# The next tile's exponential ahead of the turned unit's high parts, in clustered attention with two MLPs

**Profiler page.** How to read it: one execution, slowest core, us unless ns; L and a number is a source line. 1 busy time by engine, 2 the same in 40 slices (tenths; PEclk the granted TensorE clock), 3 DMA queues, 4 the chain that set the end, 5 groups by cost and what they waited for, 6 DMA issues and landing times.

```text
span 803.4 us, 12600 instructions
## 1 busy us (share of the span) xinstructions
PE 776.0 (97%) x3945; PEld 659.4 (82%) x3945; DVE 460.7 (57%) x849; ACT 331.7 (41%) x621; POOL 396.2 (49%) x323
## 2 busy tenths in 40 slices
PE   6899999999899999998999899999999999999997
PEld 5789898898788887887888788887888888888885
DVE  3488888889688456454444544455444444444442
ACT  2487878887688522342333433331111211121111
POOL 2535675666497075534454444435544454454451
PEclk9999999999999999999999999999999999999999
DMA  7176776768662423232323223233233433224311
GB/s 203 44 180 153 180 184 144 187 164 242 161 152 59 136 79 96 88 105 79 105 79 104 92 91 102 81 105 104 82 102 105 134 102 104 90 94 157 97 34 53
DMA packets 53244, 93.46 MB, mean 116 GB/s; under 512 B 9680, under 2 KB 16336, under 8 KB 53200
## 3 DMA queue, kind: packets, MB, share of 16 engines
q1 hardware_dynamic: 52944, 92.32, 40.6%
q10 hardware_dynamic: 256, 0.59, 0.3%
HBM read 64.52 MB, written 4.77 MB: 86 GB/s over the span
## 4 chain that ended last, share of the span: by engine, by line
PE 87%; ACT 3%; issue 3%; DMA 2%; SPq 2%; DVE 2%; POOL 1%; ACTq 0%; DVEq 0%; POOLq 0%
PE pt_ps L962 23%; PE s_ps L943 11%; PE s_ps L944 11%; PE s_ps L945 11%; PE o_ps L962 8%; PE pt_ps L912 8%; PE o_ps L930 6%; PE s_ps L896 4%; PE s_ps L898 3%; PE s_ps L867 2%; ACT probs L593 2%; DMA oh_dram<-oh_rows 1%; ACT tops_t L577 1%; DMA ka<-oh_dram 1%; POOL w_out_lo L545 1%
## 5 line engine op out<-in xcount | busy, mean ns | idle before, releaser
L544 POOL TENSOR_TENSOR w_in_lo<-w_in_raw,w_in_hi 128x512 fp32r<-128x512 f32 x92 | 118.5, 1288 | 285.2 <-DVE w_out_hi L771 285.2
L943 PE MATMUL s_ps<-x_hi,w_in_hi 128*128 128x512 f32 (+1 forms) x384 | 150.8, 393 | 6.3 <-POOL w_out_lo L545 4.7
L944 PE MATMUL s_ps<-x_lo,w_in_hi 128*128 128x512 f32 (+1 forms) x384 | 150.1, 391 | 0.0
L945 PE MATMUL s_ps<-x_hi,w_in_lo 128*128 128x512 f32 (+1 forms) x384 | 150.0, 391 | 0.0
L655 ACT ACTIVATE act_b<-s_ps,three 128x512 f32<-128x512 f32 x48 | 33.1, 689 | 216.0 <-PE s_ps L945 216.0
L545 POOL TENSOR_TENSOR w_out_lo<-w_out_raw,w_out_hi 128x512 fp32r<-128x512 f32 x92 | 119.2, 1296 | 0.0
L755 DVE TENSOR_TENSOR p_lo<-pt_ps,p_hi 128x512 fp32r<-128x512 f32 x144 | 97.0, 682 | 23.8 <-ACT p_hi L602 22.5
L823 DVE SCALAR_TENSOR_TENSOR hid_f<-act_b,s_ps 128x512 f32<-128x512 f32 x48 | 33.0, 688 | 133.6 <-ACT act_b L655 133.6
L821 DVE SCALAR_TENSOR_TENSOR hid_f<-s_ps,act_b 128x512 f32<-128x512 f32 x48 | 33.2, 692 | 130.2 <-ACT act_b L650 130.2
L602 ACT ACTIVATE p_hi<-pt_ps 128x512 fp32r<-128x512 f32 x144 | 85.8, 597 | 51.6 <-PE pt_ps L912 51.5
L749 DVE TENSOR_REDUCE neg_max<-s_ps 128x1 f32<-128x768 f32 x96 | 91.1, 949 | 8.0 <-PE s_ps L898 8.0
(11 more groups left out here) (114 smaller groups left out, 1393.7 us busy)
## 6 DMA issues: line engine op xcount, KB each, us to landing
w_in_raw<-in_w_in SPq DMA_DIRECT2D x96, 256.0 KB, 2.6
w_out_raw<-in_w_out SPq DMA_DIRECT2D x96, 256.0 KB, 2.8
qk_raw<-in_qk SPq DMA_DIRECT2D x16, 384.0 KB, 3.5
v_raw<-in_v SPq DMA_DIRECT2D x16, 192.0 KB, 3.9
qa<-qk_hi SPq DMA_DIRECT2D x16, 192.0 KB, 3.2
qb<-qk_hi SPq DMA_DIRECT2D x16, 192.0 KB, 3.5
inv_all<-inv_dram SPq DMA_DIRECT2D x16, 192.0 KB, 3.7
o_low<-o_sb SPq DMA_DIRECT2D x16, 192.0 KB, 2.9
```

The costliest lines, as they stand in the source:

```text
L544: pool.tensor_tensor(w_in_lo[:, s], w_in_raw[:, s], w_in_hi[:, s].bitcast(f32), ALU.subtract).then_inc(wl_ready, 1)
L943: pe.matmul(h_ps[j], w_in_hi[:, j, d], hi, start=d == 0, stop=False)
L944: pe.matmul(h_ps[j], w_in_hi[:, j, d], lo, start=False, stop=False)
L945: last = pe.matmul(h_ps[j], w_in_lo[:, j, d], hi, start=False, stop=d == DT - 1)
```

**Timings so far.**

| | before |
|---|---|
| median of 3 runs | 804.1 us (803.25 to 804.88) |
| the profiled execution's own time | 805.12 us |
| its span | 803.4 us |
| granted TensorE clock | 0.995 |
| TensorE busy | 776.0 us (97%) |
| VectorE busy | 460.7 us (57%) |
| ACT busy | 331.7 us (41%) |
| exponentials (L593) | 96, 898 ns each |
| high parts (L602) | 144, 597 ns each |
| low parts (L755) | 144, 682 ns each |
| row maxima (L749) | 96, 949 ns each |

**Task.**

```python
q_assign = np.argmax(np.einsum('bhsd,hcd->bhsc', q_n, c_n), axis=-1)
k_assign = np.argmax(np.einsum('bhsd,hcd->bhsc', k_n, c_n), axis=-1)
mask = q_assign[:, :, :, None] == k_assign[:, :, None, :]
scores = np.where(mask, scale * np.matmul(q, k.transpose(0, 1, 3, 2)), -1000000000.0)
attn = np.exp(scores - np.max(scores, axis=-1, keepdims=True))
attn = attn / (np.sum(attn, axis=-1, keepdims=True) + 1e-09)
x = np.matmul(attn, v)           # then to [1536, 512]
h = x @ w_in;  g = np.maximum(h, 0.0) + np.log1p(np.exp(-np.abs(h)));  x = g @ w_out
h = x @ w_in2; g = h * np.clip(h + 3.0, 0.0, 6.0) / 6.0;               y = g @ w_out2
```

**Modification.** In each pair of tiles ACT takes the exponential of tile g+1 (with the small copies that go with it in the first and third pair of a head) before the high parts of the pair's first unit, instead of after them. Nothing else moves.

```diff
                     g, u = NT * n + 2 * q, 3 * q
                     if q == 0 and n:
                         o_copy(n - 1, 0)
-                    high(n, u)
                     if q == 0 and n and n + 1 < NH:
                         exps(g + 1, extra=lambda: q_rows(n + 1))
                     elif q == 2 and n + 2 < NH:
                         exps(g + 1, extra=lambda: tops_copy(n + 2))
                     else:
                         exps(g + 1)
+                    high(n, u)
                     if q == 1 and n:
                         o_copy(n - 1, 1)
                     high(n, u + 1)
```

**Effect.** Slower: a run takes 1.7% more time than it did.

The kernel takes 817.83 us after the change (816.66 to 818.86) against 803.68 before: 1.0173 of the time, 95% interval 1.0155 to 1.0191, or 14.2 us slower. That is clear of the spread of the runs, and under 2%. The span of the profiled execution is 816.1 us instead of 803.4. TensorE's last turn starts at 278.1 us instead of 265.4, so all 12.7 us between the two spans are lost in attention. (Its last output product before starts at 273.7 us: attention ends some 15 us earlier than the 290 us given above.)

A forecast was written before the change was run, and what follows sets the result against it. VectorE's order was to become the bound: 12.8 + 2.55 + 0.63 = 16.0 us per head, 1.4 more than TensorE's 14.59, some 22 us over 16 heads. Forecast 826 us, range 813 to 834; slower 0.90.

The forecast's parts named there:

- TensorE bounds attention before, VectorE after: Attention stage: TensorE, busy 78.92 of 80 us, sets the pace before; after the change VectorE's order becomes the bound.
- A gap of 0.85 us opens on VectorE in every pair: VectorE, before the next low parts: ACT needs 1.49 us, VectorE has 0.64 us to do; 2.55 us per head.
- 0.63 us per head of small copies lengthens it: ACT: copies of 0.26 and 0.37 us ahead of two exponentials now also stand ahead of the high parts.
- VectorE's head becomes 12.8 + 3.18 = 16.0 us, 1.4 more than TensorE's 14.59: Attention, per head: VectorE's 12.8 us of work plus 2.55 and 0.63 makes 16.0 us, against TensorE's 14.59.
- Over 16 heads some 22 us, 826 us in all: Attention, whole kernel: 1.4 us more per head over 16 heads, some 22 us; 826 us predicted.
- Every pair pays alike: Attention, three pairs per head: the same 0.85 us gap in every pair, 2.55 us per head.
- The way it could have ended not slower, 801 us: Attention: maxima already far enough ahead, exponential only fills ACT's 0.85 us idle, TensorE's short waits vanish; about 801 us.
- One rival, that the small copies cost the time: ACT, rival from the experiments: cost comes from small copies moved ahead of the high parts with the exponential; no chance given.

**Why the prediction was right, and its size too large.**

The main cause of the measured 14.2 us (1.0173 of before) is a dependency chain that the change closed over two engines, not any added work. The exponential that ACT now takes first can't begin until VectorE's row maximum ends; the high parts now come after it; VectorE's next instruction, the low parts, needs them; VectorE's next maximum stands behind those low parts in program order, and the next exponential and TensorE's turn hang on that maximum. With ACT's changed order kept, and only VectorE's maximum put ahead of those low parts, the kernel took 801.46 us, 0.9992 of before (0.9977 to 1.0007): break the chain and the cost is gone. In the trace after the change TensorE's waits for exponentials in the turns are 16.8 us instead of 3.6.

- *TensorE bounds attention before, VectorE after.* Right in the main. TensorE was busy 71.93 of 72.94 us over five heads and 72.84 of 77.87 after the change. But its busy time isn't all work: with VectorE's maximum moved ahead as well, a head of the same instructions took 14.13 us, and TensorE's records fill it without a gap. So of the 14.59 us before, 0.46 was already time in which TensorE was held up, and only 0.2 of it shows as idle.
- *A gap of 0.85 us opens on VectorE in every pair, and 0.63 us per head of small copies lengthens it: 3.18 us per head.* Right to the hundredth in sum, and that is partly luck: the errors of the three pairs cancel. The forecast was 1.11 us for the first pair, 0.85 for the middle and 1.22 for the last; the gaps measured 1.19, 0.95 and 1.03 us, 3.17 per head.
- *VectorE's head becomes 12.8 + 3.18 = 16.0 us, 1.4 more than TensorE's 14.59.* This is the step that was mis-sized. A head took 15.57 us, 0.98 more; without the gaps that leaves 12.40 us for VectorE, not 12.8. I took the busy time before as fixed work. It isn't: VectorE's busy time in five heads fell from 63.41 to 61.05 us with the same 111 instructions, 0.47 us per head. About 0.20 of that was a wait inside an instruction, on row sums that GpSimd held up (1.78 us for five before, 0.79 after). About 0.21 is overlap: an instruction that starts without a gap overlaps the end of the one before in the records (after the change a low part from 175.23 follows a maximum that runs from 174.37 to 175.32), and busy time counts the overlap once. Counts times mean durations add up to 69.2 us before and 67.9 after, so 5.8 us overlapped before and 6.8 after; fewer instructions start behind a wait after the change (15 instead of 24), though the waits are longer. The small rest is in the other operations, each a little shorter.
- *Over 16 heads some 22 us, 826 us in all.* Too large by 8 us. At 0.98 us a head the product is 15.7. The profiled spans differ by 12.7, mainly because one head that was longer for other reasons cost less: before, it took 19.36 us, with a DMA wait of 3.1 us, behind which TensorE's granted clock was 0.5 (1.2 of 2.4 GHz) for 3.4 us from 205.5; after, the corresponding head took 16.86 us, with a wait of 1.6 and the clock at 1.00. Its excess over the other heads is 4.8 us before and 1.3 after.
- *Every pair pays alike.* That was implied, and it is wrong. With the change in the middle pair alone the kernel took 813.53 us (9.9 over before, 0.77 per head). With it in the first pair alone it took 807.68 (4.0 over before by the medians, 2.7 by the ratio), but an undisturbed head was only 0.02 us longer. In the first pair VectorE used to wait for scores behind two rounds of similarity products (0.75 us each on TensorE), and the gap fell into that slack: these waits were 2.9 us in five heads before, and none are listed after. The last pair was not run alone.
- *The way it could have ended not slower, 801 us, with the exponential filling ACT's idle time.* It didn't happen with VectorE's order as it was, since the maxima did not run ahead; ACT's idle time became a wait for the maximum (49.1 us instead of 5.7). Once VectorE's order was altered too the time was 801.46 us, with heads down to 14.13 us. That this is the figure of the forecast is chance: it is another kernel, and ACT still waited 32.1 us for maxima in it.

One rival, that the small copies cost the time, is ruled out as the main cause by the middle pair: no small copy stands ahead of its exponential, and by itself it costs 9.9 of 14.2 us. VectorE's altered order with ACT's old one took 807.89 us (1.0074 of before), so it holds no hidden saving. Why it is slightly slower isn't shown. In its trace undisturbed heads take 14.59 us as before, so VectorE's longer waits for scores ahead of the maxima (15.8 us instead of 8.0) cost nothing there; most of the heads that are longer are those in which GpSimd holds up the row sums, such as one of 15.56 us with a row sum of 1.18. But that trace's span, 804.1 us, is only 0.7 longer than before, and no run kept GpSimd away.

**What to carry to other kernels.**

Before two instructions of one engine change places, write down what each waits for and what the other engine has to do in the meantime: an instruction that waits for a neighbour's newest result should not stand ahead of the one that the neighbour needs next, unless the neighbour's order gives it other work for that time. The sum is then the longest cycle through both engines against the period of the engine that sets the pace; and a step with slack of its own absorbs a gap that costs in full in the step beside it. When busy time is used as work in such a sum, look for instructions of one kind whose durations differ, since the excess can be waiting, and compare counts times durations with the busy time, since neighbours overlap in the records.

**What the runs showed of the hardware that was not expected.**

A VectorE operation on 128x6 elements in SBUF (the row sums plus a constant) takes 0.16 us as a rule, and up to 1.76 us when it starts within a GpSimd operation. With the exponential moved in the first pair alone, such a sum ran from 166.24 to 168.00 us and GpSimd's subtraction from 166.15 to 167.98; with VectorE's maximum moved ahead on top of the full change one ran from 103.87 to 105.43 and GpSimd's from 103.57 to 105.41:

```profile
103.87 1.56 DVE L761 TENSOR_SCALAR row_sum<-row_sum 128x6 f32<-128x6 f32 x1
```
```profile
103.57 1.84 POOL L463 TENSOR_TENSOR qk_lo<-qk_raw,qk_hi 128x768 fp32r<-128x768 f32 x1
```

Each time the small operation ends 0.02 us after GpSimd's. The second head took 15.53 us (100.31 to 115.84) where the one ahead of it took 14.13: the 1.40 us that the operation took over 0.16. A GpSimd cast, with one input, does the same: in that trace a row sum from 75.39 to 75.79 ends 0.02 us behind a cast. The Trainium skill, SBUF — State Buffer, section "Who interferes with whom", says that a VectorE instruction in a two-port mode, which `tensor_scalar` can enter, contends with GpSimd for a shared port pair, and that the later one to issue blocks until the first ends; these rows agree on the blocking, and no row shows the mode. Where in GpSimd's work the small operation falls is a matter of timing, so a change of order elsewhere can bring such collisions or take them away.
